# Splitting weights earlier and on other engines: the order of the high and low halves in a seven-product expert layer

**Profile.** How to read it: one execution, slowest core, us unless ns; L and a number is a source line. 1 busy time by engine, 2 the same in 40 slices (tenths; PEclk the granted TensorE clock), 3 DMA queues, 4 the chain that set the end, 5 groups by cost and what they waited for, 6 DMA issues and landing times.

```text
span 754.5 us, 12483 instructions
## 1 busy us (share of the span) xinstructions
PE 693.0 (92%) x4081; PEld 627.4 (83%) x4081; DVE 574.9 (76%) x1071; ACT 462.6 (61%) x926; POOL 277.7 (37%) x483
## 2 busy tenths in 40 slices
PE   4999999999999976799998999999999999999985
PEld 4899999999899865688888888888988888788774
DVE  1999989998889987785667688766666666689884
ACT  2988888889888877634353355434333453577671
POOL 6554554556654641462318241322321003013101
PEclk9999999999999999799999999999999995999998
DMA  4122020215120000211211221521123346698991
GB/s 147 38 90 84 23 86 23 84 50 161 24 84 22 22 1 29 85 56 57 84 56 30 83 84 56 195 85 56 36 77 112 118 144 224 224 342 308 326 339 44
DMA packets 43876, 78.99 MB, mean 105 GB/s; under 512 B 3993, under 2 KB 22433, under 8 KB 43808
## 3 DMA queue, kind: packets, MB, share of 16 engines
q1 hardware_dynamic: 41680, 74.26, 29.8%
q0 software_dynamic: 1280, 3.65, 1.3%
q10 hardware_dynamic: 848, 0.22, 0.1%
HBM read 63.99 MB, written 8.39 MB: 96 GB/s over the span
## 4 chain that ended last, share of the span: by engine, by line
PE 39%; DVE 11%; DMA 5%; issue 4%; ACT 4%; POOL 0%; POOLq 0%; DVEq 0%; ACTq 0%; SPq 0%
PE psum L704 18%; PE psum L725 12%; DMA weight_raw<-in_moe_w_dram 5%; DVE w_split L1218 5%; PE psum L882 2%; ACT w_split L967 2%; PE psum L842 2%; PE psum L745 1%; PE psum L783 1%; DVE tokens L1312 1%; DVE x_ops L1213 1%; DVE x_ops L1460 1%; ACT tokens L1038 1%; DVE tokens L1324 1%; DVE x_ops L1218 1%
## 5 line engine op out<-in xcount | busy, mean ns | idle before, releaser
L704 PE MATMUL psum<-x_ops,w_split 128*128 128x384 f32 x1008 | 194.2, 344 | 21.1 <-DVE tokens L1312 19.0
L704 PEld LDWEIGHTS psum<-x_ops,w_split 128*128 128x128 f32 x1008 | 179.7, 192 | 31.9 <-DVE tokens L1312 24.6
L1218 DVE TENSOR_TENSOR w_split<-weight_raw,w_split 128x512 fp32r<-128x512 f32 (+1 forms) x174 | 156.2, 926 | 47.6 <-ACT w_split L967 46.4
L967 ACT CAST w_split<-weight_raw 128x512 fp32r<-128x512 f32 (+1 forms) x174 | 123.4, 752 | 15.4 <-DMA weight_raw<-in_moe_w_dram 15.3
L1187 DVE CUSTOM_DVE_ANT_0 masked<-psum,penalty 128x768 f32<-128x768 f32 x96 | 91.4, 952 | 23.7 <-issue 12.7
L926 ACT CAST et_hi<-psum 128x384 fp32r<-128x384 f32 x192 | 88.6, 488 | 33.5 <-PE psum L614 32.9
L1196 DVE TENSOR_TENSOR et_lo<-psum,et_hi 128x384 fp32r<-128x384 f32 x192 | 97.1, 546 | 1.4 <-ACT et_hi L926 0.7
L933 ACT ACTIVATE exps<-masked,row_bias 128x768 f32<-128x768 f32 x96 | 91.2, 950 | 10.0 <-DVE row_bias L1187 9.7
L614 PE MATMUL psum<-ident,exps 128*128 128x128 f32 x576 | 92.0, 273 | 4.9 <-DVE et_lo L1196 3.9
L725 PE MATMUL psum<-w_split,act_hi 128*128 128x512 f32 x288 | 90.8, 396 | 0.0
L614 PEld LDWEIGHTS psum<-ident,exps 128*128 128x128 f32 x576 | 69.0, 140 | 11.5 <-issue 6.0
(11 more groups left out here) (168 smaller groups left out, 1230.0 us busy)
## 6 DMA issues: line engine op xcount, KB each, us to landing
weight_raw<-in_moe_w_dram SPq DMA_DIRECT2D x64, 512.0 KB, 5.4
q_lh<-q_hl SPq DMA_DIRECT2D x32, 192.0 KB, 3.0
weight_raw<-in_moe_w_gate_dram SPq DMA_DIRECT2D x12, 512.0 KB, 3.5
weight_raw<-in_moe_w_val_dram SPq DMA_DIRECT2D x12, 512.0 KB, 3.5
weight_raw<-in_moe_w_out_dram SPq DMA_DIRECT2D x12, 512.0 KB, 3.6
v_raw<-in_v_dram SPq DMA_DIRECT2D x8, 384.0 KB, 4.9
y_rows<-tokens SPq DMA_DIRECT2D x12, 256.0 KB, 3.6
out_dram<-tokens SPq DMA_DIRECT2D x12, 256.0 KB, 3.8
```

The source lines that it names most:

```text
L704: m = pe.matmul(psum[:, bank_of(at), 0:HALF], weight(i + of_sums, part)[:, w], x_ops[:, n, x_part, kk], start=(n in (0, 1, 4) and kk == 0 ...
L967: act.copy(weight(i, 0)[:, cols], weight_raw[:, i % STAGES, cols]).then_inc(s_hi)
L1218: dve.tensor_tensor(weight(i, 1)[:, cols], weight_raw[:, i % STAGES, cols], weight(i, 0)[:, cols].bitcast(f32), ALU.subtract).then_inc(s_lo)
```

**Timings so far.**

| | us |
|---|---|
| median of 3 runs | 756.85 |
| lowest and highest run | 755.64, 761.03 |
| profiled execution, its own time | 756.27 |
| span of that profile, first to last instruction | 754.5 |
| mean granted clock of PE | 0.978 |
| PE busy | 693.0 (92%) |
| DVE busy | 574.9 (76%) |
| ACT busy | 462.6 (61%) |
| POOL busy | 277.7 (37%) |

**Reference program.**

```python
# attention over hash buckets, B=2, H=8, S=768, D=64
mask = q_bucket[:, :, :, None] == k_bucket[:, :, None, :]
scores = np.where(mask, scale * np.matmul(q, k.transpose(0, 1, 3, 2)), -1000000000.0)
attn = softmax(scores)
x = np.matmul(attn, v)                      # then 1536 tokens x 512

# first expert layer, d_ff = 1536
xn = x / rms * rms_g
g = xn @ w_gate
x = (silu(g) * (xn @ w_val)) @ w_out

# second expert layer: 8 experts, each token that passes w_skip goes to one of them
y[mask] = gate_w[mask, None] * (np.maximum(xc[mask] @ w1[e], 0.0) @ w2[e])
```

**Modification.** It has four parts.

1. ACT follows the plan `AHEAD` = 2 products earlier than DVE: at product `at` it makes the high halves that the plan has at `at + 2` (across the border of a pair), and it does those of products 0 and 1 of pair 0 ahead of the pairs. DVE stays at `at`.
2. The low halves of x operands 0 to 6 of the first batch half (`split_first_x_lo`) are done by POOL instead of DVE. 0 to 4 stand one turn later in POOL's attention loop than in DVE's; 5 and 6 behind POOL's last scaling and ahead of the weight sums of pair 1. The operands of the second half stay on DVE. DVE no longer waits for the last scaling.
3. The plan itself: six pieces in the attention's last turns instead of four and two behind, the piece of product 8 at product 10, pair 0 with 8 pieces and pair 1 with 12 (each had 10). ACT's copies of x operands 5 and 6 stand ahead of its silu table load.
4. POOL's `sum_tokens(1)` stands ahead of the weight sums of pair 6 instead of pair 5.

```diff
-    PIECES_AT = {0: 1, 2: 1, 3: 2, 5: 1, 6: 2, 7: 2, 8: 1}
+    PIECES_AT = {0: 1, 2: 1, 3: 2, 5: 1, 6: 2, 7: 2, 10: 1}
+    PIECES_OF_FIRST = ({0: 1, 2: 1, 3: 1, 5: 1, 6: 1, 7: 2, 10: 1}, {0: 2, 2: 1, 3: 2, 5: 1, 6: 2, 7: 2, 10: 2})
+    AHEAD = 2
...
-        for u in range(UNITS, UNITS + 2):
+        for u in range(UNITS, UNITS + 3):
             order["attention", u] = [next(pieces), next(pieces)]
-        order["table"] = [next(pieces), next(pieces)]
...
+    def high_pieces(pr, at):
+        n = 2 * PRODUCTS * pr + at + AHEAD
+        return PUMP["product", n // (2 * PRODUCTS), n % (2 * PRODUCTS)] if n < 2 * PRODUCTS * PAIRS else []
...
         act.wait_ge(s_pv, GROUPS)
-        act.activation(table_scratch[:, :], ident[:, 0:1], ACT.Silu).then_inc(s_table)
         for n in (5, 6):
             split_x_hi(0, n)
-        for i, piece in PUMP["table"]:
-            split_item_hi(i, piece)
+        act.activation(table_scratch[:, :], ident[:, 0:1], ACT.Silu).then_inc(s_table)
+        for at in range(AHEAD):
+            for i, piece in PUMP["product", 0, at]:
+                split_item_hi(i, piece)
...
-                for i, piece in PUMP["product", pr, at]:
+                for i, piece in high_pieces(pr, at):
                     split_item_hi(i, piece)
...
-            if UNITS - 5 <= u < UNITS:
-                split_x_lo(0, u - UNITS + 5)
...
-        for n in (5, 6):
-            split_x_lo(0, n)
-        for i, piece in PUMP["table"]:
-            split_item_lo(i, piece)
         dve.wait_ge(s_route_w, DMA)
         dve.tensor_copy(route_w[:, :, E:E + 1], skip_w.unsqueeze(2)).then_inc(s_skip)
-        dve.wait_ge(s_scaled, GROUPS)
...
+        def split_first_x_lo(n):
+            pool.wait_ge(s_x_hi, n + 1)
+            pool.tensor_tensor(x_ops[:, n, 1], A_OPS[n], x_ops[:, n, 0].bitcast(f32), ALU.subtract).then_inc(s_x_lo)
...
+            if UNITS - 4 <= u < UNITS + 1:
+                split_first_x_lo(u - UNITS + 4)
...
+        for n in (5, 6):
+            split_first_x_lo(n)
         for pr in range(1, PAIRS):
...
-            if pr == TURN_PAIR + 3:
+            if pr == TURN_PAIR + 4:
                 sum_tokens(1)
```

More of the change, by code:

```diff
@@ L440, in pumped_at @@
         pieces = iter(pieces)
-        for u in range(UNITS, UNITS + 2):
+        for u in range(UNITS, UNITS + 3):
             order["attention", u] = [next(pieces), next(pieces)]
-        order["table"] = [next(pieces), next(pieces)]
         n = FIRST
         for pr in range(PAIRS):
-            left = 2 * KINDS if pr < PAIRS - 1 else 4
+            pieces_at = PIECES_OF_FIRST[pr] if pr < len(PIECES_OF_FIRST) else PIECES_AT
+            left = sum(pieces_at.values()) if pr < PAIRS - 1 else 4
             for at in range(2 * PRODUCTS):
                 here = order["product", pr, at] = []
-                for _ in range(PIECES_AT.get(at, 0)):
+                for _ in range(pieces_at.get(at, 0)):
                     if left > 0:
@@ L1011, in act_program @@
                 split_x_hi(0, u - UNITS + 5)
-            if UNITS <= u < UNITS + 2:
+            if UNITS <= u < UNITS + 3:
                 for i, piece in PUMP["attention", u]:
```

**Forecast.** TensorE is busy 693.0 of 754.5 us, so gains come from its idle or lower-clock time. 14.8 + 3.6 + 6.4 - 0.9 - 1.9 = 22.0 us off 756.27 gives 734.3, plus 0.6: 734.9 us, range 726.5 to 743.

**Effect.** Faster: a run takes 2.9% less time than it did.

The changed kernel takes 735.57 us (median of 4 runs, 734.58 to 736.67), the kernel before 756.75 us (755.64 to 761.03): a ratio of 0.971, 95% interval 0.967 to 0.975. The forecast was 734.9 us. In a later series it took 735.69 us (733.66 to 739.03, 6 runs), beside 758.30 for the kernel before.

What follows compares the result with a forecast made beforehand.

Steps and rivals of the forecast that it cites:

- High halves two ahead: Steady pairs: ACT's earlier high halves remove the waits ahead of product 10 and their restarts, 14.8 us gained.
- Pair 1: Pair 1 has 12 pieces instead of 10, two at product 0 where PE already waits 0.62 us: -0.9 us.
- Low halves on GpSimd: End of attention: units of 2.85 us gain 4.0 us, a loss behind them costs 0.4; sum 3.6 us.
- Pair 0: From first matmul to first project_out: 19.4 us against 26.0, of which 6.4 us is taken as gain.
- The wait at product 9: Pair 0: PE waits for ACT's copy of product 7, held behind late POOL sums: 2.0 us and a restart.
- The wait at product 2: Pair 0: PE waits for ACT's first copy, behind two x_hi and the table load: 0.4 us and a restart.
- the one at product 13: Pair 0: a remaining PE wait of 0.4 us at product 13.
- Pair 4: Moving sum_tokens(1) removes a wait worth 2.3 us, but POOL's sums make product 10 late by 4.2 us: -1.9 us.
- the mild blocking: Rival: POOL's long instructions hold DVE less in pair 4 (+4.2 us) and at attention's end (+1.4): 729.3 us; chance 0.22.
- the moved wait: Rival: ACT gets high halves no earlier, product 10 stays late, 14.8 us fall away: 749.7 us; chance 0.06.
- Pair 0 stays slow: Rival: the wait at product 9 lets the clock fall, pair 0 gains 2 instead of 6.4 us: 739.3 us; chance 0.20.
- Slower: Rival: early high halves hold ACT's silus and copies in every pair, 3 us beyond PE's cover: 768 us; chance 0.02.

Runs made afterwards that it cites:

- sums spread: Changed kernel with GpSimd's four second-tile sums put one each behind the weight sums of each side of pairs 5 and 6: 730.88 us, ratio 0.9640.
- sums in halves: Changed kernel with each of GpSimd's four second-tile sums done as two instructions of 384 columns at the same place: 733.91 us, ratio 0.9682.
- sums put back: Changed kernel with sum_tokens(1) put back ahead of the weight sums of pair 5: 734.48 us, ratio 0.9684.

**Why the prediction was right, and where it was off.**

*High halves two ahead: right.* 14.8 us for the eleven pairs were forecast; outside pairs 1 and 4 the gain is 11.56 for 11.8, a pair with neither transposes nor a wait (9 and 10) takes 23.0 us as worked out, and taking the lead away brings the very waits back. That the first pairs live on it as well (2.4 us in pair 0, 2.1 in pair 1) the terms did not separate, and I carried this over into the expectation of the experiment, which was 6.6 us too small. That one product of lead is enough the prediction did not see: the second adds waits of ACT, and no gain that the interval shows.

*Pair 1: a cost that is not there.* I took 0.9 us off for two more pieces. The low halves find their inputs ready, PE waits for nothing in this pair, and the gain is 2.34. The mistake was to keep the wait of 0.62 us and to add to it; it stands ahead of product 3, not 0, and the lead takes it away as well (without the lead 0.38 us are back there).

*Low halves on GpSimd: right in sum, 3.3 for 3.6, with two errors of opposite sign.* The units came at 2.13, 3.04, 4.02 and 1.81 us, and not at an even 2.85. The 4.02 is an instruction that I had not counted: `penalty`, 0.40 us alone, took 1.76 beside a subtraction on POOL. (The scores for that mask were ready on PE at 283.15 and it started at 283.81, so the hold accounts for 0.7 us of the unit; what sets the rest is open.) The 2.13 and 1.81 are shorter than the unit of before, and I can't say by which wait. The end cost 1.10, not 0.4. The hold was about as forecast: the two low halves grew from 1.28 to 2.42 us, 1.1 us for 1.4. What failed is the 1.0 us that the missing `x_ops` was to win there. The low halves start 290.69 - 285.62 = 5.07 us behind the last mask, against 293.20 - 288.09 = 5.11 before, since DVE now stands idle for ACT's `et_hi` and for PE in its place. With the fifth subtraction on VectorE the hold is gone and 11.93 us are left, what it was before.

The Trainium skill (GPSIMD Engine Reference, section 4.1 "Engine selection") sends such work to VectorE; by that rule this part would have gained nothing. The trace agrees with its ratio (1.84 against 0.96 us). But with all seven on VectorE the kernel was 3.8 us slower between the medians, and with three of them there 1.3 us faster by stages. Here the rule held for the last three, which meet VectorE's low halves of weights or make the weight sums of pair 1 late, and not for the first four, where VectorE was the late engine.

*Pair 0: the waits right, 7.7 for 6.4, the reason in part wrong.* The wait at product 9 is where it was forecast and for the reason given, since it goes when POOL has less to do; it is 1.27 us instead of 2.0 (its terms as printed add up to 12.3 and not 12.4). The wait at product 2 is 0.25 for 0.4, the one at product 13 (0.4) did not come, and the clock stayed up. But that DVE starts the pair free of operands 5 and 6 gave nothing: with all seven low halves back on DVE pair 0 is the shortest of all lead-of-two versions, 17.50 us. Of the 7.7, 2.4 come from the lead. The rest is left for the new plan of pieces by elimination; no version takes that part away alone, so this is argued and not shown.

*Pair 4: mechanism right, the price too small.* The wait is 3.83 us where 4.0 were forecast, 4.2 with the restart; the last low half ends and product 10 starts within 0.1 us of the times worked out. What I left out is the clock: at 0.57 for most of 4 us the pair is 5.7 us longer than it is with the sums spread (28.66 against 22.98), 3.8 of them the wait and 1.9 the clock and the restart. The term was -1.9 and came to -3.3.

The halved and the spread sums settle what makes the wait. A low half took 1.7 us beside sums of 2.2 us, 1.3 beside sums of 1.4, and 0.6 with POOL quiet, and in the rows of pair 4 the held ones end right behind the end of a sum.

The Trainium skill (SBUF — State Buffer, "Who interferes with whom") says that a VectorE instruction with two SBUF inputs and a GpSimd one that reads SBUF keep each other out for a whole instruction, and that a VectorE `tensor_scalar` can do so as well when it runs in a two-port mode. The trace agrees on the first: 6.94, 5.30 and 2.48 us for the four subtractions. On the second it shows the hold, 1.76 against 0.40 us for the bf16 `penalty`, but not the mode in which it ran.

Two terms were too low (pairs 0 and 1, by 3.0 us together), two too high (pair 4 and the end of attention, by 1.8), so some of the closeness of 22.0 to 23.0 is luck. That the time is within 0.7 us of the forecast is more luck: the stages gained 1.0 us more than the sum, and attention reached its last units 1.9 us later, which no term has. Of the rivals the mild blocking and the moved wait are out. "Pair 0 stays slow" holds for no profile with a lead of two; a part of it, the clock, is real at another place. "Slower" is out as a time, but ACT's waits in front of high halves, 20.1 us in all, are its mechanism under PE's cover.

**What to carry to other kernels.**

Where an in-order engine stands in front of an item that another engine could have made earlier, look at what is queued behind that item: here 1.2 us a pair came from casts that stood one product too late, and moving them cost no work at all. Here a second engine took work off a late one at a gain of 2 to 3 us by stages, at twice the price, but its long instructions must not fall in a row beside that engine's two-input ones; spread them, or cut them shorter. Price a wait of the matmul engine with the stretch at half clock that may follow it.

**What was not expected of the hardware.**

*The clock falls behind short waits, and not each time.* Behind 1.34 us (sums in halves) it stayed up, and also behind 2.03 us in pair 4 of the kernel before; behind 1.87 (sums put back) and 3.83 it fell. So the length of the wait alone does not decide it. Every version in which POOL keeps the fifth subtraction has the same wait of 2.01 or 2.02 us ahead of the expert layer, and of those seven profiles four show a fall behind it and three none. The same kernel did both; the rows of its second profile, then of its first:

```profile
294.00:296.00 2.00, 2.00 (x9) 2.00 (x8) 1.65 (x4) 0.00 (x0) 0.27 (x1) 0.50 0.38 135
```

```profile
294.00:296.00 2.00, 1.91 (x12) 1.87 (x13) 2.00 (x5) 0.67 (x2) 0.00 (x0) 1.00 0.76 251
```

From the last mask to the expert layer it then takes 14.2 to 14.6 us instead of 13.0, and with a lead of one the fall reaches into pair 0 as well. With three or all of the low halves on VectorE that wait is 0.88 or 0.89 us, and none of four profiles shows a fall. How often it falls in timed runs the profiles can't say.

*A one-input bf16 instruction of VectorE is held too*: 0.40 us alone, 1.76 beside POOL's 1.84. It stands in the longest unit at the end of attention (4.02 us) in every version with the first subtractions on GpSimd, at 1.76 or 1.77 us each time; with all of them on VectorE it takes 0.41 us.
